# An attention and two-MLP kernel: the u @ w_out product by Strassen's algorithm per six tiles, outside the tile loop

### Which function is being tuned?

```python
def _attn_ref(q, k, v, n_global, n_local):      # 8 global keys, 96 local ones
    scores = scale * np.matmul(q, k.transpose(0, 1, 3, 2))
    ...
    scores = np.where(keep, scores + bias, -1000000000.0)
    a = np.exp(scores - np.max(scores, axis=-1, keepdims=True))
    a = a / (np.sum(a, axis=-1, keepdims=True) + 1e-09)
    return np.matmul(a, v)

def _moe_ref(x, w_in, w_out, g_ln):             # 512 -> 1024 -> 512
    h = x @ w_in
    e = np.exp(h - np.max(h, axis=-1, keepdims=True))
    solu = h * (e / (np.sum(e, axis=-1, keepdims=True) + 1e-09))
    mu = np.mean(solu, axis=-1, keepdims=True)
    var = np.mean((solu - mu) ** 2, axis=-1, keepdims=True)
    return ((solu - mu) / np.sqrt(var + 1e-06) * g_ln) @ w_out

def _moe2_ref(x, w_in, w_out):                  # 512 -> 2048 -> 512
    h = x @ w_in
    return (h * (1.0 / (1.0 + np.exp(-h)))) @ w_out
```

### Which lines change?

`project` leaves the tile loop. The loop only stores u transposed, in float32 (`copy_u`, ScalarE). Per group of six tiles seven block products follow (`project(n)`, each 24 matmuls of 384 columns), with weight sums made once in the loop, block sums of u (`mix_first_u`, `mix_u`), splits of each block (`slot_high`, `slot_low`) and sums of the results (`mix_project`, `keep_project`, `keep_corner`, `complete_corner`). They give x1 transposed, so `turn_x1` goes. Scores of all tiles are unsplit float32, the head splits on GpSimd go, and each score pair has its own PSUM bank. `norm_u` moves from VectorE to GpSimd, and the orders of all engines are rewritten. The core of the diff (PE; then ACT, DVE and POOL):

```diff
-            def scores(t, p):
...
-                for e in range(2):
-                    h = 2 * b + e
-                    dst = score_ps[b][:, e * KEYS:(e + 1) * KEYS]
-                    keys = k_split[s][:, h * KEYS:(h + 1) * KEYS]
-                    nc.tensor.matmul(dst, q_hi[s][:, h * P:(h + 1) * P], keys, start=True, stop=False)
-                    last = nc.tensor.matmul(dst, q_lo[s][:, h * P:(h + 1) * P], keys, start=False, stop=True)
-                last.then_inc(scores_done, 1)
-            def early_scores(t, half):
-                keys, queries = raw_of(t, 0)
...
+                elif t > 2:
+                    pe.wait_ge(masked_done, PAIRS * (t - 1) + 2 * half + 2)
+                    if half == 1:
+                        for r in range(2):
+                            after(pe, u_copied[r], t - 3)
                 for e in range(2):
                     h = 2 * half + e
                     for unit in range(2):
                         rows = slice(unit * DH, unit * DH + DH)
                         dst = score_bank(t, 2 * half + unit)[:, e * KEYS:(e + 1) * KEYS]
-                        last = nc.tensor.matmul(dst, queries[rows, h * P:(h + 1) * P],
-                                                keys[rows, h * KEYS:(h + 1) * KEYS], start=True, stop=True)
+                        last = nc.tensor.matmul(dst, q_raw[t % 2][rows, h * P:(h + 1) * P],
+                                                k_raw[t % 2][rows, h * KEYS:(h + 1) * KEYS], start=True, stop=True)
                         if e == 1:
                             last.then_inc(scores_done, 1)
...
             def turn_u(t, r):
                 if r == 0:
                     pe.wait_ge(u_done, t + 1)
-                    x1_taken(pe, t - 2)
-                else:
-                    pe.wait_ge(u_lo_done, 2 * t + 1)
+                    pe.wait_ge(masked_done, PAIRS * min(t + 4, TILES))
+                after(pe, u_copied[r], t)
                 for c in range(4):
-                    last = nc.tensor.transpose(turn_ps[:, c * P:(c + 1) * P],
+                    last = nc.tensor.transpose(u_turn_ps[r][:, c * P:(c + 1) * P],
                                                solu[:, (4 * r + c) * P:(4 * r + c + 1) * P], identity[:, :])
                 last.then_inc(u_turned, 1)
 
-            def project(t, r, part=None):
-                chunks = range(4 * r, 4 * r + 4)
...
-                for c in chunks:
-                    for m, (u, w) in enumerate(((u_hi, w_out_hi), (u_hi, w_out_lo), (u_lo, w_out_hi))):
-                        last = nc.tensor.matmul(x1_ps[:, :], u[:, c * P:(c + 1) * P], w[:, c, :],
-                                                start=(c == 0 and m == 0), stop=(c == KF - 1 and m == 2))
-                if part != 0:
-                    last.then_inc(project_done, 1)
-            def turn_x1(t):
...
+            def project(n):
+                g, i = n // 7, n % 7
+                w_slot, u_slot = PROJECT[i]
+                pe.wait_ge(slot_done, n + 1)
...
+                hi, lo = u_slots[n % RING]
+                for m in range(2):
+                    for k in range(KH):
+                        cols = slice(k * HALF_D + m * P, k * HALF_D + (m + 1) * P)
+                        for q, (w, u) in enumerate(((wp_hi, hi), (wp_hi, lo), (wp_lo, hi))):
+                            last = nc.tensor.matmul(project_ps[n % 2][:, m, :], w[:, w_slot, cols], u[:, k, :],
+                                                    start=(k == 0 and q == 0), stop=(k == KH - 1 and q == 2))
+                last.then_inc(project_done, 1)
 
             def step(i):
 
+                turn_probs(i, 0)
+                scores(i + 1, 0)
+                scores(i + 1, 1)
+                hidden(i - 1, 0)
+                turn_probs(i, 1)
+                hidden(i - 1, 1)
+                turn_probs(i, 2)
+                hidden(i - 1, 2)
+                turn_probs(i, 3)
+                hidden(i - 1, 3)
+                for p in range(PAIRS):
+                    values(i, p)
                 turn_u(i - 2, 0)
-                hidden(i - 1, 0)
-                turn_probs(i, 0)
                 turn_u(i - 2, 1)
-                hidden(i - 1, 1)
-                turn_probs(i, 1)
-                turn_x1(i - 3)
-                project(i - 2, 0, 0)
-                turn_probs(i, 2)
-                project(i - 2, 0, 1)
-                scores(i + 1, 0)
-                turn_probs(i, 3)
-                scores(i + 1, 1)
-                project(i - 2, 1, 0)
-                all_values(i)
-                project(i - 2, 1, 1)
-                scores(i + 1, 2)
-                scores(i + 1, 3)
 
...
             T = TILES
+            project(0)
+            for k in range(KD):
+                hidden(T - 1, k)
             turn_u(T - 2, 0)
-            hidden(T - 1, 0)
             turn_u(T - 2, 1)
-            hidden(T - 1, 1)
-            turn_x1(T - 3)
-            project(T - 2, 0)
-            project(T - 2, 1, 0)
-            product(0, 1)
-            product(0, 6)
-            project(T - 2, 1, 1)
-            product(0, 2)
-            product(0, 7)
+            project(1)
+            project(2)
+            project(3)
             turn_u(T - 1, 0)
-            product(0, 5)
-            product(0, 4)
             turn_u(T - 1, 1)
-            project(T - 1, 0)
-            turn_x1(T - 2)
-            project(T - 1, 1)
-            product(0, 3)
+            for n in range(4, 7 * GROUPS):
+                project(n)
+            for n in (1, 6, 2, 7, 5, 4, 3):
+                product(0, n)
             use(0, 11)
-            turn_x1(T - 1)
...
+            def copy_u(t):
+                g, at = t // GROUP_TILES, t % GROUP_TILES * P
+                if t == GROUP_TILES:
+                    act.wait_ge(wp_done, 7)
+                for r in range(2):
+                    act.wait_ge(u_turned, 2 * t + r + 1)
+                    nc.scalar.activation(u_f[g][:, r * KH:(r + 1) * KH, at:at + P],
+                                         u_turn_ps[r].rearrange("p (k n) -> p k n", k=KH), ACT.Copy).then_inc(u_copied[r], 1)
...
+            def slot_high(n):
...
+                else:
+                    act.wait_ge(project_done, n - 2)
...
+                nc.scalar.activation(u_slots[n % RING][0][:, :, :], u_block(g, slot), ACT.Copy).then_inc(slot_hi_done, 1)
...
+            def step(i):
+                copy_probs_t(i, 0)
+                square(i - 2)
+                exps(i + 1, 0)
+                exps(i + 1, 1)
+                copy_probs_t(i, 2)
+                exps(i + 1, 2)
+                exps(i + 1, 3)
+                if i == 4:
+                    wp_high(A11)
+                    wp_high(A12)
+                elif i == 5:
+                    wp_high(A22)
+                    wp_high(S1)
+                elif i == 6:
+                    wp_high(S3)
+                    wp_high(S2)
+                elif i == 7:
+                    wp_high(S4)
+                elif i == TILES - 2:
+                    slot_high(0)
+                elif i == TILES - 1:
+                    slot_high(1)
+                hidden_exp(i - 1)
+                x_high(i)
+                copy_u(i - 2)
 
...
+            def slot_low(n):
+                g, slot = n // 7, PROJECT[n % 7][1]
+                dve.wait_ge(slot_hi_done, n + 1)
+                hi, lo = u_slots[n % RING]
+                nc.vector.tensor_tensor(lo[:, :, :], u_block(g, slot), hi[:, :, :].bitcast(F32),
+                                        ALU.subtract).then_inc(slot_done, 1)
+            def mix_first_u(g):
+                dve.wait_ge(slot_done, 7 * g + 1)
+                dve.wait_ge(u_copied[0], GROUP_TILES * (g + 1))
+                b11, b12 = u_block(g, B11), u_block(g, T3)
+                nc.vector.tensor_tensor(b11, b12, b11, ALU.subtract).then_inc(u_first_mixed, 1)
...
             def step(i):
 
-                mask(i, 2)
-                mask(i, 3)
-                u_low(i - 2, 0)
-                reciprocals(i, 1)
-                if i == GROUP_TILES + 3:
-                    mix_x(0, T1)
-                elif i == GROUP_TILES + 4:
-                    mix_x(0, T2)
-                u_low(i - 2, 1)
-                hidden_max(i - 1)
-                copy_probs_t(i, 1)
-                hidden_solu(i - 1)
-                if i == TILES - 1:
-                    x_set_low(0, T2)
-                    x_set_low(0, T3)
-                if there(i - 3):
-                    x1_low(i - 3)
+                hidden_solu(i - 2)
+                x_low(i - 1)
+                hidden_mean(i - 2)
+                if i == 2:
+                    reciprocals(2, 1)
                 mask(i + 1, 0)
                 mask(i + 1, 1)
-                if i == GROUP_TILES + 3:
-                    mix_x(0, T3)
-                elif i == GROUP_TILES + 4:
-                    mix_x(0, T4)
-                norm_u(i - 1)
+                mask(i + 1, 2)
```

(115 more changed lines are left out.)

911 lines of the change are left out of this document (393 added, 518 removed).

### What did one profiled run look like?

How to read it: one execution, slowest core, us unless ns; L and a number is a source line. 1 busy time by engine, 2 the same in 40 slices (tenths; PEclk the granted TensorE clock), 3 DMA queues, 4 the chain that set the end, 5 groups by cost and what they waited for, 6 DMA issues and landing times.

```text
span 486.8 us, 7977 instructions
## 1 busy us (share of the span) xinstructions
PE 479.8 (99%) x2758; PEld 413.3 (85%) x2758; DVE 302.3 (62%) x729; ACT 273.2 (56%) x607; POOL 220.4 (45%) x288
## 2 busy tenths in 40 slices
PE   7999999999999999999999999999999999999997
PEld 5667888888888888889889888989999988988995
DVE  6987756576567677665475657655475446545542
ACT  5988546576566566845754455454463454344422
POOL 6435409669668779232614441344225431344200
PEclk9999999999999999999999999999999999999999
DMA  8992014452442440302322211222026201220003
GB/s 235 289 251 76 21 51 114 122 140 62 131 131 62 127 136 4 125 0 88 93 81 88 87 25 62 86 88 80 7 85 220 87 13 74 88 86 2 0 1 129
DMA packets 17178, 44.37 MB, mean 91 GB/s; under 512 B 2320, under 2 KB 2320, under 8 KB 17136
## 3 DMA queue, kind: packets, MB, share of 16 engines
q1 hardware_dynamic: 16976, 43.47, 29.2%
q10 hardware_dynamic: 160, 0.37, 0.3%
HBM read 40.69 MB, written 3.15 MB: 90 GB/s over the span
## 4 chain that ended last, share of the span: by engine, by line
PE 97%; DMA 1%; DVE 1%; ACT 1%; issue 0%; SPq 0%; ACTq 0%; DVEq 0%
PE hidden_ps L1175 24%; PE x_ps L1010 14%; PE hidden_ps L961 11%; PE score_ps L1198 9%; PE x_t_ps L948 5%; PE x_t_ps L1198 5%; PE x_ps L1198 5%; PE probs_t_ps L1198 5%; PE turn_ps L1198 5%; PE probs_t_ps L913 4%; PE hidden_ps L978 2%; PE turn_ps L991 2%; PE score_ps L902 2%; PE score_ps L883 1%; PE score_ps L884 1%; PE turn_ps L1022 1%
## 5 line engine op out<-in xcount | busy, mean ns | idle before, releaser
L859 POOL TENSOR_TENSOR wo_lo<-w_raw,wo_hi 128x512 fp32r<-128x512 f32 x32 | 41.4, 1316 | 145.7 <-ACT wo_hi L1445 145.7
L1457 ACT ACTIVATE act_hi<-mix_c 128x384 fp32r<-128x384 f32 x64 | 33.7, 526 | 96.5 <-DVE mix_c L1836 96.2
L717 POOL TENSOR_SCALAR probs<-probs,exp_inv 128x232 f32<-128x232 f32 x72 | 34.7, 499 | 50.7 <-DVE exp_inv L1607 48.7
L1278 ACT ACTIVATE probs<-logits,low_logit 128x232 f32<-128x232 f32 x96 | 45.5, 478 | 3.1 <-DVE low_logit L1594 2.8
L1836 DVE TENSOR_TENSOR mix_u<-hidden_ps,mix_p 128x384 f32<-128x384 f32 x16 | 8.9, 558 | 57.0 <-PE hidden_ps L1175 57.0
L1010 PE MATMUL x_ps<-w_out_hi,u_hi 128*128 128x512 f32 x96 | 40.6, 423 | 0.0
L1841 DVE TENSOR_TENSOR act_lo<-mix_c,act_hi 128x384 fp32r<-128x384 f32 x64 | 36.1, 567 | 6.3 <-ACT mix_c L1458 5.5
L1010 PE MATMUL x_ps<-w_out_hi,u_lo 128*128 128x512 f32 x96 | 37.9, 395 | 0.0
L1010 PE MATMUL x_ps<-w_out_lo,u_hi 128*128 128x512 f32 x96 | 37.5, 391 | 0.0
L961 PE MATMUL hidden_ps<-w_in_hi,x_hi 128*128 128x512 f32 x80 | 32.9, 412 | 0.0
L1594 DVE CUSTOM_DVE_ANT_0 logits<-score_ps,bias 128x232 f32<-128x232 f32 x88 | 30.6, 395 | 3.4 <-issue 3.4
(11 more groups left out here) (215 smaller groups left out, 1445.3 us busy)
## 6 DMA issues: line engine op xcount, KB each, us to landing
w_raw<-w SPq DMA_DIRECT2D x16, 1024.0 KB, 4.9
v_sb<-v_win SPq DMA_DIRECT2D x11, 448.0 KB
late_k_raw<-k_t SPq DMA_DIRECT2D x16, 232.0 KB, 4.3
k_raw<-k_t SPq DMA_DIRECT2D x14, 232.0 KB, 3.7
out<-out_sb SPq DMA_DIRECT2D x12, 256.0 KB, 2.1
w_in_raw<-w_in SPq DMA_DIRECT2D x4, 512.0 KB, 8.7
w_out_raw<-w_out SPq DMA_DIRECT2D x4, 512.0 KB, 13.2
late_q_raw<-q_t SPq DMA_DIRECT2D x16, 128.0 KB, 4.1
```

The source lines that it names most:

```text
L717: last = nc.gpsimd.tensor_scalar(probs[p][:, e, :], probs[p][:, e, :], exp_inv[:, p, e:e + 1], 0.0, ALU.mult, ALU.add)
L859: nc.gpsimd.tensor_tensor(wo_lo[j % 2][:, c, :], w2_raw[j % 2][:, c, BANK:2 * BANK], wo_hi[j % 2][:, c, :].bitcast(F32), ALU.subtract).the ...
L1278: last = nc.scalar.activation(probs[p][:, e, :], logits[b][:, e, :], ACT.Exp, scale=-1.0, bias=low_logit[:, b, e:e + 1], accum_out=exp_sum ...
L1457: nc.scalar.activation(act_hi[c][:, :], mix_c[c][:, :], ACT.Silu)
```

### What were the times without the change?

| | |
|---|---|
| time, median of 3 runs | 488.87 us (488.81 to 489.18) |
| profiled execution: span | 486.8 us |
| profiled execution: PE / PE weight loads busy | 479.8 (99%) / 413.3 (85%) us |
| DVE / ACT / POOL busy | 302.3 (62%) / 273.2 (56%) / 220.4 (45%) us |
| granted TensorE clock | full in all 40 slices |
| HBM read, written | 40.69 MB, 3.15 MB |

### What did the forecast say?

The prediction took TensorE (PE) to bound the kernel. From 488.9 us it took 15 us for projections and transposes and 1 us more, and added 9 us of waits: about 481 us, range 474 to 490 us.

### What happened to the run time?

Run time went up by 2.7%.

| | before | after |
|---|---|---|
| time, median | 489.02 us (488.81 to 489.93) | 502.12 us (500.33 to 503.61) |
| ratio, 95% interval | | 1.0266 (1.0241 to 1.0291) |
| profiled execution: its time, its span | 488.87, 486.8 us | 500.33, 498.2 us |
| PE busy | 479.8 us (99%) | 470.0 us (94%) |
| HBM read | 40.69 MB | 35.53 MB |

The kernel became 13.1 us slower. The profiled execution is the shortest of its four; the other three ran at a mean granted clock of 0.989 to 0.997 and had spans of 499.8 to 501.4 us, so the traces account for 11.4 us between the spans, and some 1.7 us up to the difference of the medians is not traced. The page of after: span, busy times, the 40 slices, and the chain of waits with the shares by engine and by line, which answer to the earlier trace rows.

A forecast was written before the change was run, and what follows sets the result against it.

The forecast's parts named there:

- 16 us of PE work: Whole kernel: the 15 us and 1 us subtracted from 488.9 us in the forecast's sum.
- 9 us of waits: Given back: 5 us of waiting over ten loop steps and 4 us more behind the loop.
- What bounds the kernel: TensorE (PE) bounds the kernel, so PE work taken away shortens the run, unless the new order leaves PE waiting.
- Projections and transposes, -15 us: Project matmuls of 68 to 71 us become 58.5 us, saving 10 to 12; with x1 transposes (4.3 us) about 15 us.
- The work left in a step, "about 12 us": Tile loop: the step of 18.06 us becomes about 12 us of PE work.
- another 1 us: The 1 us subtracted beside the 15 us in the sum 488.9 - 15 - 1 + 9; no source named.
- the scores about even: Scores in the tile loop: a tile's 16 float32 records cost some 1.6 us, as the 16 split ones do.
- about 472 us: PE busy time in the changed kernel would fall to about 472 us.
- Waits in the loop, "0.5 us a step, 5 us": Tile loop: chain hidden, max, exponential, solu, next hidden has less PE work to hide behind; 0.5 us per step over ten.
- Waits behind the loop, "4 us": POOL block sums and two splits pace projections; first products have no projections between them: 4 us more.
- The strongest way to the other side, 496 us: Loop bound by DVE-ACT-PE round trip, 13.8 us a step instead of 12; 5 us at projections; slower had chance 0.12.
- the forecast left each 9 us: Loop step: without splits of u and x1, the norm and part of the copies, DVE and ACT keep about 9 us.

### Why the prediction of 481 us was wrong

The forecast was 481 us, the measured time 502.12. The main cause is waiting: the changed kernel leaves PE idle for 21.2 us that the kernel before filled, in a stretch where its work shrank by only 8.7 us. With the order of the engines' lists put right and the block sums moved from GpSimd to VectorE, the same 2758 matmul records (PE busy 470.2 against 470.0 us) took 482.95 us, 19.2 us less. So the new arithmetic, well ordered, was worth some 6 us over the kernel before; the order and the place of the sums in which it came cost 19.

The miss adds up as follows. The forecast took 16 us of PE work off the kernel and gave 9 us of waits back. The profiled execution had 8.7 us less PE work (7.3 short) and 21.2 us of waits (12.2 more), and 1.1 us less from the second product step on: 11.4 us longer instead of 7 us shorter. So two steps failed: the waits, above all those behind the loop, and the assumption that the rest of PE's work would stay as it was.

**What bounds the kernel.** The forecast said that PE bounds the kernel. Right of the kernel before: PE was busy without a gap from 31.9 to 241.3 us. But that was read as a property of the kernel, while it was one of its lists: each of its steps of 18.06 us had 6.3 us of projection matmuls and x1 transposes (four pieces of 1.46 to 1.50 us and 0.36), which covered the round trips of the other engines. The change took out just that cover.

**Projections and transposes, -15 us.** The forecast took 68 to 71 us of projection matmuls against 58.5. Right: twelve times four pieces, 5.91 us together, were 70.9 us; fourteen products of 4.22 us (72 matmuls between 174.29 and 186.94, 0.176 us each) are 59.0 us, and the x1 transposes, 4.3 us, are gone. That is 16.2 us.

**The work left in a step, "about 12 us".** The forecast's sum took the 16 us off whole, so the rest of a step had to stay at 18.06 - 5.91 - 0.36 = 11.8 us. The step without its waits took 12.4 to 12.6 us. From start to start, `hidden` took 6.02 us where it had 5.69, `turn_u` 0.93 (98.19 to 99.12) where it had 0.71, and the scores and the transposes of the probabilities 0.13 more. `hidden` is cut in four pieces instead of two, and the first matmul of a piece behind transposes starts its follower later. Timeline of PE in the changed kernel:

```profile
103.08 0.60 PE L922 MATMUL odd_ps<-identity,probs 128*116 128x128 f32 x4
103.44 0.48 PE L969 MATMUL hidden_ps<-w_in_hi,x_hi 128*128 128x512 f32 x1
103.75 0.39 PE L969 MATMUL hidden_ps<-w_in_lo,x_hi 128*128 128x512 f32 x1
103.98 0.40 PE L969 MATMUL hidden_ps<-w_in_hi,x_lo 128*128 128x512 f32 x1
```

The first follower starts after 0.31 us, the next after 0.23. With two of the four pieces put together `hidden` took 5.82 us, so a cut costs about 0.2 us. Ten steps of 0.67 us are 6.7 us, which leaves 9.5 of the 16.2; the windows show 8.7, and the last 0.8 is not accounted for. The forecast's sum takes off another 1 us for which it names nothing; it calls the scores about even, and they were (16 unsplit records from start to start in 1.77 us in most steps and up to 1.98, 16 split ones in 1.86). That it had PE busy at about 472 us, near the 470.0 measured, is luck: it is the time of 488.9 less 16, while the busy time started from 479.8.

**Waits in the loop, "0.5 us a step, 5 us".** The size was nearly right for the steady step (0.49 to 0.70 us, 5.4 in all), but by luck, for the reason was not. The forecast named the chain hidden, max, exponential, solu and next hidden, which would cost by its length. What the rows show is an entry of VectorE's list (the copy of the turned probabilities) behind another that waits for ScalarE. With the two exchanged, and no instruction changed, the step fell from 13.14 to 12.4 us and the time to 496.27. Waits for u_f (1.8 us) and x_lo (1.6 us) came on top and were not forecast, 8.5 us in the loop by the windows. Behind the first stand the high parts of the weights, in pairs ahead of the hidden exponential on ScalarE; spread one by one over the lists of ScalarE and VectorE, they left the kernel at 492.13 us.

**Waits behind the loop, "4 us".** The step that failed most: it was 8.25 us at the projections and 4.4 us in the first product step, 12.7 in all. The mechanism at the projections had been named (block sums on GpSimd and two splits as the pace), but no sum was made of it. GpSimd's sum took 5.0 us and VectorE's split of 1.74 us up to 4.20, against 4.22 us of PE per product; and GpSimd's list mixes in the sums of x1, 2.5 us each. With the sums of u cut to 32 columns (nearly all of them left out) the waits for the low parts fell from 8.3 to 0.5 us and the kernel took 492.76 us. The first product step was taken as even; in truth its sums and splits had been covered by projections too, and changing the order of VectorE's list there alone gave 498.63 us, PE's waits in it falling from 4.5 to 1.3 us.

**Do the gains add up?** Not fully. The copy ahead of the mask took 5.9 us off the changed kernel, the spread weights 4.1 more, the small sums of u 9.4 and the order in the first product step 3.5, 22.8 us together; the kernel that mends all of these took off 19.2. But the 9.4 us are of a kernel that leaves sums out, while the last one makes them, on VectorE. And a repair of one place alone could bring nothing: spreading the weights on ScalarE's list only, with VectorE's low parts left in pairs and the first projection moved into the last loop step, gave 501.09 us where the copy alone had given 496.27.

**The strongest way to the other side, 496 us.** A step of 13.8 us with the engines' round trip as the bound, and 5 us at the projections. It was near in its numbers, a step of 13.14 us (14.66 in one case) and 8.25 us, but not in its mechanism: the step fell to 12.4 us when two entries changed places, so the length of the round trip did not bound it. A slower kernel had the chance 0.12 in the forecast, and deserved more: VectorE and ScalarE had been busy 11.6 and 11.8 us of each step, of which the forecast left each 9 us, in a step of 12. It was so on average (by the windows of the loop, 87.9 and 94.3 us of 131.8, 8.8 and 9.4 us in a step of 13.14); but each list also waits within the step.

**GpSimd and VectorE side by side.** Timelines of the changed kernel, DVE, then POOL:

```profile
189.55 1.74 DVE L1598 TENSOR_TENSOR u_slot_lo<-u_f,u_slot_hi 128x1536 fp32r<-128x1536 f32 x1
...
199.79 3.41 DVE L1598 TENSOR_TENSOR u_slot_lo<-u_f,u_slot_hi 128x1536 fp32r<-128x1536 f32 x1
203.12 0.94 DVE L1630 TENSOR_TENSOR x_f<-even_ps,kept_sum 128x768 f32<-128x768 f32 x1
203.99 3.39 DVE L1739 TENSOR_TENSOR own_x_lo<-x_f,own_x_hi 128x768 fp32r<-128x768 f32 x1
```

```profile
162.11 3.49 POOL L773 TENSOR_TENSOR u_f<-u_f 128x1536 f32<-128x1536 f32 x1 [2.23 <-DVE u_f L1606]
...
201.54 5.03 POOL L773 TENSOR_TENSOR u_f<-u_f 128x1536 f32<-128x1536 f32 x1
```

A split of 1536 columns took 1.74 us alone (at 189.55) and 3.38 to 4.20 beside GpSimd's sums, one of 768 columns 0.95 alone and 3.39 to 4.25 beside; the sum at 203.12 us, one of whose inputs is in PSUM, kept its 0.94 us. The Trainium skill, "GPSIMD Engine Reference", section "Specifications", says that the two engines share SBUF interfaces, and that a VectorE instruction with two SBUF inputs contends with GpSimd; by that statement the trace agrees, in kind and in the exception.

The ends show what the contention is: the two take turns, a whole instruction at a time, and do not share a slower path. The split at 199.79 us ends 1.62 us after GpSimd's sum of 199.09 to 201.58 us has ended, so nearly its whole 1.74 us comes behind it; the same 1.62 or 1.63 us stands at 188.76, 210.69 and 224.02 us. The 768-column split at 203.99 us ends 0.81 us after GpSimd's next sum (end 206.57), and that sum in turn ends 3.37 us after the split that was running when it began (end 203.20); alone it takes 3.49 us, at 162.11 us, where VectorE had no instruction with two SBUF inputs beside it. In the run with unused sums a sum of 32 columns took 1.77 us on GpSimd beside a split (203.22 us), and 0.25 where none ran (212.70 us). So what an instruction loses is what is left of the other engine's, and no factor of its own length. How the 8.3 us of waits divide between this and GpSimd's plain length was not settled: with the small sums and, behind each, sums that nobody reads, meant to keep only the contention, a wait of 6.3 us came up elsewhere and the kernel took 501.66 us.

**Moved to the other engine.** Section 4.1, "Engine selection", of the same page of the Trainium skill has GpSimd about twice as slow as VectorE for sums of two inputs. By that statement the trace agrees: 3.49 against 1.75 us for 128x1536 alone; 5.0 us is with the wait for a split. With the sums on VectorE and the order mended, the stretch from the last loop step to the first products has 0.74 us of PE idle in 77.0, and VectorE is busy no longer than in the changed kernel (327.8 against 328.4 us), for its fourteen splits of u, which no longer wait for those sums, took 25.5 us instead of 34.1.

### What carries over to other kernels?

When matmuls leave a stage, recount what they covered: write each engine's list for one step beside the new, shorter PE work, and look for an entry that PE needs behind one that waits. A busy sum of 9 us in a step of 12 does not show such a wait, and repairing it takes no work away: exchanging two lines was worth 5.9 us here, the whole repair, with the block sums on VectorE, 19. Where products follow each other at 4.2 us each, the preparation of one (5.0 us of sum on GpSimd, and splits that wait for it and then take 3.4 to 4.2 us) has to be priced per product and beside its neighbours, not as an average. Here a GpSimd sum held up VectorE's work on two SBUF tensors until it ended, so it cost more than it took off VectorE, which makes the same sum in 1.75 us.

### What did the runs show of the hardware?

- A short idle time of PE can be followed by a lower clock, and cost again. In the 482.95 us kernel PE was busy only 1.59 of 4.0 us (224 to 228 us, granted clock 1.00), and in the next 4.0 us the granted clock was 0.58, so mostly the level of 1.2 GHz and not 2.4, though PE was then busy throughout. Behind the idle time of 6.29 us in the run with unused sums the clock was 0.50 for 4 us and 0.91 for 4 more. The gaps of 1.4 to 3.0 us among the projections of the changed kernel did not show it in the profiled execution (clock 1.00 in that stretch).
- VectorE's work on two SBUF tensors and GpSimd's sums ran one after the other, by whole instructions: seven VectorE splits of the changed kernel ended 1.62 to 1.63 us (1536 columns, 1.74 alone) or 0.81 to 0.82 us (768 columns, 0.95 alone) after the GpSimd sum beside them, and so took up to 4.25 us. A VectorE sum with an input in PSUM was not held up (0.94 us).
- Unsplit float32 scores of 64-row halves cost PE about the same as the split ones: 16 records in 1.76 to 1.98 us, against 1.86.
